# Second layer's up products: partial sums in two PSUM banks, and the below-zero half of the leaky step on ScalarE

### What does this kernel compute?

```python
# attention in a window of 64, over q, k, v of (4, 8, 576, 64), gives x of (2304, 512)
h = x @ moe_w_in                      # first layer, d_ff = 2048
g = moe_s * maximum(h, 0) ** 2 + moe_b
x2 = g @ moe_w_out
h = x2 @ moe2_w_in                    # second layer
g = maximum(h, 0.0) + alpha * minimum(h, 0.0)
out = g @ moe2_w_out
```

### What was edited?

In the second layer's pairs, products 0, 2, 4 and 5 are added on top of one another in one bank by TensorE (`start` is false from the second on), and 6 on top of 3 in the other bank, which product 1 had first. The seven factors go to the products in another order (`CHAINED`). ScalarE copies the first bank after products 0, 2 and 4 (`keep_chain`); VectorE adds such a copy to the other bank for three quarters (`chain_sum`, three in place of seven additions), and the fourth quarter is the first bank as it stands after product 5. The quarters are finished in the order 0, 2, 1, 3 (`PLACE`). In all but a tile's first pair ScalarE makes max(-h, 0) times alpha in two instructions (`below`), and VectorE's second instruction of the leaky step subtracts it from max(h, 0); in the first pair VectorE makes both, as before. The waits follow: product 0 of a pair now waits for the last of the three additions of the pair before (`bank_free`, n == 0). Each bank is swapped at every pair.

```diff
--- before.py
+++ after.py
@@ -52,6 +52,8 @@
 
 
     PRODUCTS = (0, 2, 5, 1, 6, 4, 3)
+    CHAINED = (0, 2, 5, 4, 1, 6, 3)
+    PLACE = (0, 2, 1, 3)
     QUARTERS = ((0, 0), (1, 0), (1, 1), (0, 1))
     SUMS_AT = (4, 5, 6, 7)
     FACTOR_AT = (5, 6, 7, 8, 9, 10, 11)
@@ -132,6 +134,9 @@
     def made_beside(k, q):
 
         return range(MADE_BY[7 * k + q], MADE_BY[7 * k + q + 1])
+
+    def products(w):
+        return CHAINED if w else PRODUCTS
 
     def rows_order(w):
         return ROWS if w else ROWS_A
@@ -179,6 +184,7 @@
         made = [at.rearrange("p (w n) -> p w n", w=2) for at in made_mem]
         partial = plain_mem[:, 6656:7424].rearrange("p (b t) -> p b t", b=2)
         scratch = plain_mem[:, 4608:5760].rearrange("p (b t) -> p b t", b=3)
+        under = [plain_mem[:, at:at + TILE] for at in (5376, 6272)]
         rows_out = [plain_mem[:, at:at + 512] for at in (5760, 7424, 7936, 10624, 11136, 11648)]
         zeros = relu[:, 0, 0:128]
         wide = plain_mem[:, 5632:5632 + 3 * WIN]
@@ -203,6 +209,8 @@
 
         def product_bank(k, n):
 
+            if k >= PER:
+                return hid[(k + (n in (1, 3, 6))) % 2]
             return ((hid[0], hid[1]) if k else (bank_x, bank_y))[(7 * k + n) % 2]
 
         factors = nc.dram_tensor("factors_scratch", (2 * PER, 7, 128, 512), F32, kind="Internal").ap()
...
@@ -294,7 +305,7 @@
 
         def hidden(k, n):
 
-            return scratch[:, n % 2]
+            return scratch[:, (PLACE[n] if k >= PER else n) % 2]
 
         def early_banks(part):
 
...
@@ -684,6 +695,20 @@
                 if half == 1:
                     mm.then_inc(down_done, 1)
 
+            def bank_free(k, n):
+
+                p = k - PER
+                if p == 0 and n < 2:
+                    pe.wait_ge(summed, 7 * k + n - 1)
+                elif n == 0:
+                    pe.wait_ge(quarter_made, 3 * p)
+                elif n == 1:
+                    pe.wait_ge(h_active, 4 * k - 1)
+                elif n in (2, 4, 5):
+                    pe.wait_ge(chain_kept, 3 * p + (2, 4, 5).index(n) + 1)
+                else:
+                    pe.wait_ge(quarter_made, 3 * p + (3, 6).index(n) + 1)
+
             def multiply(k, n):
 
                 w, c = divmod(k, PER)
@@ -694,6 +719,8 @@
                     pe.wait_ge(*x_read(NJ - 1))
                 elif k == 1 and n < 2:
                     pe.wait_ge(hid_read, C_A)
+                elif k >= PER:
+                    bank_free(k, n)
                 elif n == 2:
                     pe.wait_ge(copied, k + 1)
                 else:
@@ -702,7 +729,8 @@
                     for m, (wi, xi) in enumerate(((0, 0), (0, 1), (1, 0))):
                         mm = pe.matmul(product_bank(k, n)[:, 0:TILE], ring[k % 2][:, n, wi, cc * 128:(cc + 1) * 128],
                                        xc[n][:, xi, cc * TILE:(cc + 1) * TILE],
-                                       start=(cc == 0 and m == 0), stop=(cc == 1 and m == 2))
+                                       start=(cc == 0 and m == 0 and not (k >= PER and n in (2, 4, 5, 6))),
+                                       stop=(cc == 1 and m == 2), skip_group_check=k >= PER)
                 mm.then_inc(product, 1)
 
             def gather_first(k, n):
@@ -974,7 +1002,7 @@
                                    ACT.Copy).then_inc(acc_read_act, 1)
 
             def factor_high(tt, n):
-                i = PRODUCTS[n]
+                i = products(tt)[n]
                 if tt == 0:
                     act.wait_ge(up_done, C_A - NF + FREED_BY_UP[n] + 1)
                     if n == 0:
@@ -1005,15 +1033,42 @@
                     act.wait_ge(summed, 7 * k - 2)
                 act.activation(partial[:, 0, :], product_bank(k, 0)[:, 0:TILE], ACT.Copy).then_inc(copied, 1)
 
+            def keep_chain(k, i):
+
+                p = k - PER
+                act.wait_ge(product, 7 * k + 2 * i + 1)
+                if p == 0 and i < 2:
+                    act.wait_ge(summed, 7 * k - 2 + 2 * i)
+                elif i == 0:
+                    act.wait_ge(quarter_made, 3 * p - 1)
+                else:
+                    act.wait_ge(quarter_made, 3 * p + i - 1)
+                act.activation(partial[:, i % 2, :], product_bank(k, 2 * i)[:, 0:TILE], ACT.Copy).then_inc(chain_kept, 1)
+
             def quarter_bias(k, n):
                 act.wait_ge(h_active, 4 * k + n + 1)
                 act.activation(hidden(k, n), hidden(k, n), ACT.Identity, bias=b_sb, scale=s_sb).then_inc(q_biased, 1)
 
+            def below(k, n):
+
+                f = 2 * (k % PER) + QUARTERS[n][1]
+                p, at = k - PER, under[PLACE[n] % 2]
+                if n == 1:
+                    of = product_bank(k, 5)[:, 0:TILE]
+                    act.wait_ge(product, 7 * k + 6)
+                else:
+                    of = hidden(k, n)
+                    act.wait_ge(quarter_made, 3 * p + (1, None, 2, 3)[n])
+                act.wait_ge(h_active, 4 * k + max(PLACE[n] - 1, 0))
+                act.activation(at, of, ACT.Relu, scale=-1.0).then_inc(h_under, 1)
+                act.wait_ge(h_under, 4 * (p - p // PER - 1) + PLACE[n] + 1)
+                act.activation(at, at, ACT.Copy, scale=alpha[:, f:f + 1]).then_inc(h_below, 1)
+
             def quarter_high(k, n):
                 if k < PER:
                     act.wait_ge(q_biased, 4 * k + n + 1)
                 else:
-                    act.wait_ge(h_active, 4 * k + n + 1)
+                    act.wait_ge(h_active, 4 * k + PLACE[n] + 1)
                 if k == 0:
                     act.wait_ge(up_done, C_A - NF + QUARTER_FREED_BY_UP[n] + 1)
                 elif k == 1 and n == 0:
@@ -1171,13 +1226,16 @@
             for k in range(PER, NK):
                 w, c = divmod(k, PER)
                 last, new = w < NW - 1 and c == PER - 1, c == 0
-                copy_first(k)
+                keep_chain(k, 0)
+                if not new:
+                    below(k, 0)
                 if last:
                     factor_high(w + 1, 0)
                     factor_high(w + 1, 1)
                 if new:
                     factor_high(w, 4)
                 quarter_high(k, 0)
+                keep_chain(k, 1)
                 if new and w > 1:
                     rows_copied(w - 1, 0)
                 if new:
@@ -1188,21 +1246,28 @@
                     rows_copied(w - 1, 1)
                 if new:
                     factor_high(w, 6)
+                if last:
+                    factor_high(w + 1, 3)
                 if new and w > 1:
                     rows_copied(w - 1, 2)
-                if last:
-                    factor_high(w + 1, 3)
+                keep_chain(k, 2)
+                if new:
+                    rows_copied(w - 1, 3 if w > 1 else 0)
+                if not new:
+                    below(k, 2)
+                quarter_high(k, 2)
+                if not new:
+                    below(k, 1)
+                if new and w == 1:
+                    rows_copied(0, 1)
                 quarter_high(k, 1)
-                if new and w > 1:
-                    rows_copied(w - 1, 3)
-                if new and w == 1:
-                    for n in range(3):
-                        rows_copied(0, n)
+                if not new:
+                    below(k, 3)
                 if w == 1:
                     for n in range(2):
                         split(NP + 2 * c + n)
-                quarter_high(k, 2)
                 if new and w == 1:
+                    rows_copied(0, 2)
                     rows_copied(0, 3)
                 if new:
                     rows_copied(w - 1, 4)
@@ -1403,17 +1468,34 @@
                     dve.wait_ge(q_ready, 4 * k + n // 2 - 1)
                 dve.tensor_tensor(to, product_bank(k, made_by)[:, 0:TILE], of, ALU.add).then_inc(summed, 1)
 
+            def chain_sum(k, n):
+
+                made_by, less = ((1, 1), None, (3, 3), (6, 2))[n]
+                p, i = k - PER, (0, None, 1, 2)[n]
+                dve.wait_ge(product, 7 * k + made_by + 1)
+                dve.wait_ge(chain_kept, 3 * p + less)
+                dve.wait_ge(q_ready, 4 * k + (-1, None, 0, 2)[n])
+                dve.tensor_tensor(hidden(k, n), product_bank(k, made_by)[:, 0:TILE], partial[:, (0, None, 0, 1)[n]],
+                                  ALU.add).then_inc(quarter_made, 1)
+
             def leak(k, n):
 
                 f = 2 * (k % PER) + QUARTERS[n][1]
-                place, below = hidden(k, n), scratch[:, 2]
-                dve.wait_ge(summed, 7 * k + (1, 4, 5, 7)[n])
-                if k >= 1 or n >= 1:
-                    dve.wait_ge(h_active, 4 * k + n)
-                dve.tensor_scalar(below, place, 0.0, alpha[:, f:f + 1], ALU.min, ALU.mult).then_inc(h_below, 1)
-                dve.wait_ge(h_below, 4 * (k - PER) + n + 1)
-                dve.scalar_tensor_tensor(out=place, in0=place, scalar=0.0, in1=below,
```

(44 more changed lines are left out.)

### What does the profiler show before the change?

One profiled execution on the slowest core, in us unless ns is written; L12 is line 12 of the kernel. 1 busy time (PEld: TensorE's weight loads), 2 busy tenths in 40 slices (PEclk: granted clock), 3 DMA queues, 4 the chain that ended last, 5 costly groups with the idle time before them and its releaser, 6 DMA issues.

```text
span 842.2 us, 14883 instructions
## 1 busy us (share of the span) xinstructions
PE 835.9 (99%) x5462; PEld 773.6 (92%) x5462; DVE 573.1 (68%) x1382; ACT 338.8 (40%) x841; POOL 14.7 (2%) x30
## 2 busy tenths in 40 slices
PE   8999999999999999999999999999999999999998
PEld 7999999999999999999999988888898898898887
DVE  7776676667666366667779676779665678665664
ACT  7666555565565354444445321224211123211111
POOL 6000000000000000000000000000000000000000
PEclk9999999999999999999999999999999999999999
DMA  6744368876444632777767765444653444544402
GB/s 233 273 153 144 114 214 295 277 220 233 157 170 139 231 108 77 279 256 281 257 213 251 250 202 147 140 142 120 225 159 117 113 125 113 189 123 116 119 5 76
DMA packets 81464, 148.58 MB, mean 176 GB/s; under 512 B 8432, under 2 KB 25584, under 8 KB 81392
## 3 DMA queue, kind: packets, MB, share of 16 engines
q1 hardware_dynamic: 81392, 147.63, 54.3%
HBM read 107.23 MB, written 40.37 MB: 175 GB/s over the span
## 4 chain that ended last, share of the span: by engine, by line
PE 98%; DVE 1%; DMA 1%; issue 0%; POOL 0%; SPq 0%; DVEq 0%; ACT 0%
PE hid L703 27%; PE hid L651 16%; PE acc L681 16%; PE acc L753 16%; PE acc L728 5%; PE bank_x L753 4%; PE bank_y L753 4%; PE bank_x L783 2%; PE bank_x L774 2%; PE bank_y L732 1%; PE bank_x L732 1%; PE bank_x L838 1%; PE bank_y L838 1%; DMA plain_mem<-in_qk 1%; PE bank_x L703 0%; PE bank_y L703 0%
## 5 line engine op out<-in xcount | busy, mean ns | idle before, releaser
L703 PE MATMUL hid<-split_mem 128*128 128x384 f32 x1302 | 257.1, 335 | 0.0
L703 PEld LDWEIGHTS hid<-split_mem 128*128 128x128 f32 x1302 | 228.0, 188 | 15.5 <-issue 1.1
L1404 DVE TENSOR_TENSOR plain_mem<-hid,plain_mem 128x384 f32<-128x384 f32 x217 | 118.2, 554 | 110.7 <-PE hid L703 110.6
L1023 ACT ACTIVATE split_mem<-plain_mem 128x384 fp32r<-128x384 f32 x128 | 67.3, 526 | 279.9 <-DVE plain_mem L1415 278.9
L753 PE MATMUL acc<-w_out,split_mem 128*128 128x512 f32 x576 | 148.3, 393 | 0.0
L651 PE MATMUL hid<-split_mem 128*128 128x384 f32 (+2 forms) x780 | 147.2, 337 | 0.0
L681 PE MATMUL acc<-split_mem,w_out 128*128 128x384 f32 x768 | 145.1, 337 | 0.0
L651 PEld LDWEIGHTS hid<-split_mem 128*128 128x128 f32 x780 | 133.3, 188 | 2.5 <-issue 2.4
L681 PEld LDWEIGHTS acc<-split_mem,w_out 128*128 128x128 f32 x768 | 133.1, 188 | 1.2 <-issue 0.2
L753 PEld LDWEIGHTS acc<-w_out,split_mem 128*128 128x128 f32 x576 | 106.7, 188 | 16.9
L1428 DVE TENSOR_TENSOR split_mem<-plain_mem,split_mem 128x384 fp32r<-128x384 f32 x128 | 70.8, 553 | 32.8 <-ACT split_mem L1023 32.4
(11 more groups left out here) (130 smaller groups left out, 802.8 us busy)
## 6 DMA issues: line engine op xcount, KB each, us to landing
split_mem<-factors_scratch SPq DMA_DIRECT2D x224, 256.0 KB, 2.8
factors_scratch<-plain_mem SPq DMA_DIRECT2D x88, 256.0 KB, 2.7
plain_mem<-in_qk SPq DMA_DIRECT2D x15, 640.0 KB, 5.3
plain_mem<-in_v SPq DMA_DIRECT2D x18, 512.0 KB, 4.3
plain_mem<-in_w_in_a SPq DMA_DIRECT2D x24, 256.0 KB, 3.2
factors_scratch<-split_mem SPq DMA_DIRECT2D x24, 256.0 KB, 3.2
plain_mem<-x_scratch SPq DMA_DIRECT2D x8, 768.0 KB, 5.7
out<-plain_mem SPq DMA_DIRECT2D x17, 256.0 KB, 3.4
```

What stands on the lines that cost most here:

```text
L703: mm = pe.matmul(product_bank(k, n)[:, 0:TILE], ring[k % 2][:, n, wi, cc * 128:(cc + 1) * 128], xc[n][:, xi, cc * TILE:(cc + 1) * TILE], s ...
L1023: act.activation(quarter(k, n)[:, 0], hidden(k, n), ACT.Copy).then_inc(q_hi, 1)
L1404: dve.tensor_tensor(to, product_bank(k, made_by)[:, 0:TILE], of, ALU.add).then_inc(summed, 1)
```

### How long did it take before?

| | |
|---|---|
| time, median of 3 runs (lowest to highest) | 844.18 us (843.89 to 844.27) |
| the profiled execution's own time | 844.1 us |
| its span | 842.2 us |
| PE busy (TensorE matmul) | 835.9 us, 99% |
| PEld busy (TensorE weight load, overlaps PE) | 773.6 us, 92% |
| DVE busy (VectorE) | 573.1 us, 68% |
| ACT busy (ScalarE) | 338.8 us, 40% |
| granted TensorE clock | 1.0 of full speed |

### What happened to the run time?

New time over old: 1.0079, so slower.

The changed kernel took 850.73 us (850.54 to 851.04), the kernel before, run beside it, 844.22 us: a ratio of 1.0079 with a 95% interval of 1.0066 to 1.0091. It is slower by 6.5 us, outside the predicted range of 843.7 to 847.0. The profiled execution has a span of 848.9 us, 6.7 us more than before.

The account below looks back on a forecast made before the run. TensorE was taken to bound the second layer, with no matmul removed. The kernel before's 844.2 us, plus 0.2 us at the very end and about 0.1 us of scattered waits, gave 844.5 us, range 843.7 to 847.0.

Parts of the forecast that it names:

- TensorE bounds the second layer: Second layer, 50 us stretch shown: TensorE busy 50.00 us, VectorE 33.50, ScalarE 13.42; no matmul is removed.
- fragments of a wait: Second layer: all the change could win, since the VectorE and ScalarE loads are not on the path.
- The stretch from 700 to 750 us: Second-layer profile window from which the forecast read TensorE as busy for 50.00 of 50 us.
- The tightest new wait: Next pair's product 0 waits for the last addition: chain 5.5 to 5.8 us, window 5.82 us, just fits.
- About 0.1 us of scattered waits: Term of the sum for waits at no named place in the kernel: about 0.1 us added.
- At the very end 0.2 us more: Kernel's end: TensorE waits for the third quarter, some 0.2 us beyond the 0.26 us it sat idle.
- The prediction's way to a slower result: Handovers not overlapping: chain 6.05 us, product 0 stops 0.23 us in each of 20 pairs, 849 us; chance of slower 0.24.

### Why was the prediction wrong?

The second layer works pair by pair: TensorE makes seven up products of a pair (0 to 6) and, between them, the down product of the pair before. In the second layer's first tile of 768 tokens only, the weights of each pair's down product are also split there into high halves (ScalarE) and low halves (VectorE).

The main cause: in that tile, the split of the down weights came too late. The change put two new instructions of ScalarE, 0.53 and 0.62 us long, in front of the split of the two weight pieces of a pair. TensorE's first down product waits for the low halves of these pieces, and its weight loads came 0.92 to 1.02 us late at each of seven pairs. With the split alone moved to the middle of the pair, in the changed kernel, the time fell from 850.73 to 845.01 us. With the below-zero half given back to VectorE, and the split left where the change has it in ScalarE's order, it fell to 843.45 us. With the split alone moved late in the kernel before, the time rose from 844.24 to 849.51 us.

The ledger of the 6.5 us, from the distances between first down products: the seven pairs of that tile took 116.5 us against 110.4 us before, 6.1 us more; the very last pair took 0.44 us more. Together 6.5 us. The 6.1 us are not all the split's: in the last of the seven, product 0 of the next pair stood still too (0.64 us without a weight load), and that pair took some 0.55 us more than the others.

Point by point:

- That TensorE bounds the second layer, so that with no matmul removed only fragments of a wait can be won, was right. TensorE's busy time hardly moved, 835.9 to 837.2 us, though VectorE lost 78 us of work. No version was faster than the kernel before by more than 1.0 us. What was won, 843.34 us at best, can be had with none of the change, by splitting the weights early: in the kernel before, TensorE already lost 0.13 us in each of seven pairs. The stretch from 700 to 750 us, by which the prediction went, lies in later tiles and has none of these.
- The tightest new wait was said to be that of product 0 for the last addition of the pair before, behind ten instructions of 5.60 us, with handovers 5.5 to 5.8 us, in a window of 5.82 us. Right in size for a regular pair: the chain measured 5.75 us (5.50 us of durations and 0.25 us net of handovers) and product 0 did not stop. One Relu more in this chain lengthened it to 6.31 us and stopped TensorE for 0.47 us in each regular pair, 855.02 us in all; so it had about 0.1 us to spare.
- "Tightest" was wrong, and this is the step that failed. The prediction followed the waits that the change rewrote and left out a wait that it did not touch: the first down product of a pair in that tile waits for the split weights, and the diff moves that split behind two of the new instructions. An estimate from instruction times: from the end of the third-finished quarter's maximum to the second low half there are a high half of 0.53 us, two new instructions of 1.15 us, 1.14 us of split and a low half of 0.69 us, 3.5 us in all; TensorE has until then only the last addition and the weight loads of products 0 and 1 to wait for, 2.7 us (518.15 to 520.84 us in the trace after). That makes it 0.8 us late; 0.95 us was measured.
- About 0.1 us of scattered waits was the term that should have held it; the stops in that tile added 6.1 us.
- At the very end 0.2 us more than the 0.26 us of idle time were expected. The mechanism was right, the size was less than half of the real one: 0.72 us of idle time, 0.46 us more. With the split early, and with the last pair's leaky step left to VectorE, the last pair took 13.61 in place of 14.16 us.
- The prediction's way to a slower result, 849 us by product 0 standing still for 0.23 us in each of 20 pairs, lay near the measured time for a wrong reason. The kernel after has its stops in seven pairs of one tile, none at product 0 of a regular pair, and one there in that tile's last pair.

That ScalarE had room did not help. It was busy for 13.42 of 50 us, and yet giving it the below-zero half alone, in the kernel before, cost 16 us (860.22 us), at other waits than those of the change: products 1 and 2 of the next pair stood still, mostly in the same tile. The two new instructions stand in a chain that hands work from one engine to the other and back, and everything behind them in ScalarE's order comes later.

With the additions in two banks and the leaky step left to VectorE the kernel took 843.45 us, as much as the kernel before with its split early (843.34 us): the part of the change that uses TensorE's banks neither wins nor loses once the split is in time. With the split early, the whole change took 845.01 us, so that the part that uses ScalarE still costs some 1.6 us.

### What carries over to other kernels?

An engine with much idle time still has an order: before instructions are put into it, look at what stands behind them there, and which waits of the bounding engine it feeds, also those that the change leaves as they are and those that only one tile has. Work with no input from the chain, like the splitting of weights here, is better placed early, in an idle stretch of both engines, than in the chain's last steps. Even there it has a price where other work meets it: in the tile's last pair it held the chain up by 1.25 us. When the bounding engine does not lose work, relief of another engine wins nothing; compare every stage's period with the best one in the same trace, which in the kernel before showed 0.13 us lost in each of seven pairs.

### What did the runs show of the hardware?

An instruction of ScalarE on 128 x 384 float32 with a scale from memory took 617 ns (a Copy), and one with a constant scale 526 ns, 91 ns less (a Copy and a Relu alike). The Trainium skill, "ScalarE: Activation LUTs", section "What ACT_TABLE_LOAD costs", says that a per-partition pointer operand adds some 93 ns and that instructions back to back overlap by as much. The trace agrees: 91 ns for the operand, and an overlap of 0.10 us where the Relu on the bank begins at 756.06 us, before the instruction from 755.63 us on (0.53 us) has ended.

Handovers between ScalarE and VectorE cost 0.03 to 0.13 us each here (753.17 + 0.56 to 753.76 is 0.03 us, and 756.57 + 0.62 to 757.32 is 0.13 us). A chain of ten instructions, with five changes from one engine to the other, took 5.75 us where the durations alone add up to 5.50 us. Adding a product onto a bank that already held a sum cost TensorE nothing that shows: where nothing stopped it, a pair took 15.64 us with and without it.
